# Token scales of a mixture-of-experts stage: worked out around the first expert tile instead of during the second and third

## The chip, the cores and the metric
The kernel runs on one core of a Trainium2 chip. The metric is the device time of one execution in microseconds (us). A core has TensorE (matrix products, PE in the profile), VectorE (DVE), ScalarE (ACT), GpSimd (POOL) and SyncE (SP, which here only issues transfers). Each engine works through its own list in order, and they wait for one another by semaphores.

## What is computed
Three stages in a row, all in float32. The first is a gated recurrent attention over 4 x 768 tokens with 8 heads of 40. The second sends each of the 3072 tokens to one of 8 experts. The third is a gated feed-forward layer. The change lies in the second:

```python
def _moe_ref(x, w_gate, w_output_gate, w1, w2):
    logits = x @ w_gate
    e_idx = np.argmax(logits, axis=1)
    probs = np.exp(logits - logits.max(-1, keepdims=True))
    probs /= probs.sum(-1, keepdims=True) + 1e-09
    gate_w = probs[np.arange(N), e_idx]
    eom = 1.0 / (1.0 + np.exp(-(x @ w_output_gate)))
    for e in range(E):
        mask = e_idx == e
        h = np.maximum(x[mask] @ w1[e], 0.0)
        out[mask] = gate_w[mask, None] * eom[mask, e, None] * (h @ w2[e])
# then: out2 = (sigmoid(out @ w_gate2) * (out @ w_val2)) @ w_out2
```

The factor `gate_w * eom` of a token is its scale. As the chosen expert has the largest logit, `gate_w` is 1 over the sum of exponentials.

## The kernel before
The attention stage leaves the tokens in DRAM sorted by expert (`xs_sorted`), and the logits of both kinds for all tokens in SBUF (`keep.logits`, 128 partitions x 24 x 16). `feed_forward` then has an expert part and a gated part.

The expert part runs over 31 tiles of 128 sorted tokens (28 hold tokens in this input: expert 0 has four tiles, experts 1 to 4 have three each, 5 to 7 four each). Each float32 operand is split into a high part, rounded to the format in which TensorE is fast, and a low part, the rest, and a product is the sum of three. So for every tile TensorE transposes the input (L1461), runs layer 1 (`layer1`, L1472 and L1473), transposes the hidden tile (`h_transposes`, L1481), and runs layer 2 (`layer2`, 24 products, L1489 to L1491). The order is pipelined by hand: step t does h_transposes(t-1), layer1(t), the input transposes of t+1 and layer2(t-1).

ScalarE in step t applies relu to half of the hidden tile (L1212), rounds the next input (`x_high`, L1201), copies the result of t-1 out (L1207, L1208) and rounds the transposed hidden tile (`hh`, L1226, two casts). VectorE in step t applies relu to the other half (L1369), makes the low part of the next input (`x_low`, L1365), and makes the low part of the hidden tile (`hl`, L1380, two). layer2(t) waits for both parts.

GpSimd prepares expert weights in three slots: `split` for one expert waits until the slot is free (for experts 1 and 2 it is at once, for expert 3 when the last tile of expert 0 is through layer 2), issues two small transfers into the slot (L113) and three for the raw weights of the next expert (L93), and makes the high and low parts with two casts (L122) and three subtractions (L130), all from SBUF to SBUF. The low parts for expert 0 are made by VectorE (`first_low_part`, L141). Expert 1's split waits for the last of these. TensorE waits at each step for the weights of its tile's expert.

The token scales and the sorted places are worked out by VectorE in three parts between its other work: `places()` (five small operations and a copy, L1331 to L1337) in step 0, `chosen()` (eight operations on 24 x 8 logits per partition, L1343 to L1351) in step 1, and `scales()` (six on 24 elements, L1356 to L1361) in step 2. Between the last two, ScalarE takes two exponentials (L1220, L1221) in its step 2. The scales are first used by GpSimd after its last expert, in `sorted_tokens`, which sends them with the token numbers to a table in DRAM. Nearly every operation of the three parts is waited for by VectorE itself before the next (`small`), as each reads what the one before wrote.

Of the kernel before, what the change touches and what calls it, by code (L numbers as in the profile page):

```python
# [82 lines left out]
def raw_parts(raw):  # L83

    return (raw[:, 0:KF * F1].rearrange("p (k n) -> p k n", n=F1), raw[REM:P, KF * F1:(KF + 1) * F1],
            raw[:, (KF + 1) * F1:RAW].rearrange("p (k n) -> p k n", n=DM))
# [9 lines left out]
def slot_parts(keep, at):  # L96

    wt = keep.wt
    return dict(hi1=wt[:, bass.ds(at, L1LO)].rearrange("p (k n) -> p k n", n=F1),
                lo1=wt[:, bass.ds(at + L1LO, L1LO)].rearrange("p (k n) -> p k n", n=F1),  # L100
                hi2=wt[:, bass.ds(at + L2HI, FE * DM)].rearrange("p (k n) -> p k n", n=DM),
                lo2=wt[:, bass.ds(at + L2LO, FE * DM)].rearrange("p (k n) -> p k n", n=DM),
                rem_hi=wt[0:REM, bass.ds(at + L1REM, F1)],
                rem_lo=wt[REM:P, bass.ds(at + L1REM, F1)])
# [31 lines left out]
def first_low_part(dve, nc, keep, n):  # L136

    part = slot_parts(keep, 0)
    raw = raw_parts(keep.raw[0])[(0, 2, 1)[n]]
    low, high = ((part["lo1"], part["hi1"]), (part["lo2"], part["hi2"]), (part["rem_lo"], part["rem_lo"]))[n]  # L140
    nc.vector.tensor_tensor(low, raw, high.bitcast(F32), ALU.subtract).then_inc(keep.w_ready, 1)  # L141
# [798 lines left out]
def feed_forward(nc, keep, xs_d, ys_d, tab_d, w1_d, w2_d, wgv_d, wo_d, out_d):  # L940
# [11 lines left out]
    with ExitStack() as stack:  # L952
# [242 lines left out]
        def _(act):  # L1195
# [3 lines left out]
            def x_high(t):  # L1199
                act.wait_ge(xt_done, t + 3)  # L1200
                nc.scalar.copy(xh[:], p_x).then_inc(xh_done, 1)  # L1201

            def result(t, j, i):
                act.wait_ge(l2_done, t + 2)
                act.wait_ge(y_out[j], i * 16 + 16)
                lone(act)
                nc.scalar.copy(y[j][:, 0:DM], p_y).then_inc(y_kept, 1)  # L1207
                nc.scalar.copy(y[j][:, DM:DX], p_y[:, KF * P:DM]).then_inc(y_done, 1)  # L1208

            def step(t, j, i):  # L1210
                act.wait_ge(l1_done, t * 2 + 1)
                nc.scalar.activation(h[:, 0:HW], p_h[0][:], ACT.Relu).then_inc(relu_a, 1)  # L1212
                if isinstance(t, int) and t == LAST:
                    for k in range(KB):
                        gx_high(0, k, 0)
                else:
                    x_high(t + 1)
                if isinstance(t, int) and t == 2:
                    act.wait_ge(shifted_ready, 2)
                    nc.scalar.activation(shifted, shifted, ACT.Exp).then_inc(scale_exps, 1)  # L1220
                    nc.scalar.activation(chosen_gate[:], chosen_gate[:], ACT.Exp, scale=-1.0).then_inc(scale_exps, 1)  # L1221
                if not (isinstance(t, int) and t == 0):
                    result(t - 1, (j + 2) % 3, i)
                for n in range(2):
                    act.wait_ge(th_done, t * 2 + (n + 1))
                    nc.scalar.copy(hh[:, n * FB // 2:(n + 1) * FB // 2, :], p_th[n]).then_inc(hh_done, 1)  # L1226
# [9 lines left out]
            def gx_high(T, k, par):  # L1236
                act.wait_ge(gxt_done, T * KB + (k + 1))
                lone(act)
                nc.scalar.copy(gxh[:, bass.ds(par, 1), k, :].rearrange("p u t -> p (u t)"), x_bank(T, k)[:]).then_inc(gxh_done, 1)
# [30 lines left out]
            for t in range(4):  # L1270
                step(t, t % 3, (t - 1) // 3)
            with act.Fori(1, (MT - 1) // 3 - 1) as i:
                for j in (1, 2, 3):
                    step(i * 3 + j, j % 3, i)
            for t in range(LAST - 2, MT):
                step(t, t % 3, (t - 1) // 3)
# [15 lines left out]
        def _(dve):  # L1292
# [4 lines left out]
            def small(ins):  # L1297

                done[0] += 1
                ins.then_inc(scale_steps, 1)  # L1300
                dve.wait_ge(scale_steps, done[0])
# [27 lines left out]
            def places():  # L1329

                small(nc.vector.tensor_scalar(shift[:], keep.num[:, 0:E - 1, :], -float(REG), None, ALU.add))  # L1331
                small(nc.vector.tensor_tensor(past, keep.pos_all[:].to_broadcast([P, NU, E - 1]),
                                              keep.region[:, 1:E, :].rearrange("p e o -> p o e").to_broadcast([P, NU, E - 1]), ALU.is_ge))
                small(nc.vector.tensor_tensor(past, past, shift[:].rearrange("p e o -> p o e").to_broadcast([P, NU, E - 1]), ALU.mult))
                small(nc.vector.tensor_reduce(moved[:], past, AX.X, ALU.add))
                small(nc.vector.tensor_tensor(moved[:], moved[:], keep.pos_all[:], ALU.add))
                nc.vector.tensor_copy(keep.pos[:], moved[:].rearrange("p u o -> p (u o)"))  # L1337

            def chosen():

                U2 = [P, NU, E]
                lg = keep.logits[:, 1:NU + 1, 0:E]
                small(nc.vector.tensor_reduce(largest[:], lg, AX.X, ALU.max))  # L1343
                nc.vector.tensor_tensor(shifted, lg, largest[:].to_broadcast(U2), ALU.subtract).then_inc(shifted_ready, 1)

                small(nc.vector.tensor_tensor(one, lg, largest[:].to_broadcast(U2), ALU.is_equal))
                small(nc.vector.tensor_tensor(one, one, keep.rank8[:].to_broadcast(U2), ALU.mult))
                small(nc.vector.tensor_reduce(largest[:], one, AX.X, ALU.max))
                small(nc.vector.tensor_tensor(one, one, largest[:].to_broadcast(U2), ALU.is_equal))
                small(nc.vector.tensor_tensor(one, one, keep.logits[:, 1:NU + 1, E:2 * E], ALU.mult))  # L1350
                nc.vector.tensor_reduce(chosen_gate[:], one, AX.X, ALU.add).then_inc(shifted_ready, 1)  # L1351

            def scales():

                dve.wait_ge(scale_exps, 2)
                small(nc.vector.tensor_reduce(sum_exp[:], shifted, AX.X, ALU.add))  # L1356
                nc.vector.tensor_scalar(chosen_gate[:], chosen_gate[:], 1.0, None, ALU.add)
                small(nc.vector.tensor_scalar(sum_exp[:], sum_exp[:], 1e-9, None, ALU.add))
                nc.vector.reciprocal(sum_exp[:], sum_exp[:])
                small(nc.vector.reciprocal(chosen_gate[:], chosen_gate[:]))  # L1360
                nc.vector.tensor_tensor(pay[:, :, 1:2], sum_exp[:], chosen_gate[:], ALU.mult).then_inc(pay_ready, 1)  # L1361

            def x_low(t):
                dve.wait_ge(xh_done, t + 1)
                nc.vector.tensor_tensor(xl[:], p_x, xh[:].bitcast(F32), ALU.subtract).then_inc(xl_done, 1)  # L1365

            def step(t):
                dve.wait_ge(l1_done, t * 2 + 2)
                nc.vector.tensor_scalar(h[:, HW:F1], p_h[1][:], 0.0, None, ALU.max).then_inc(relu_b, 1)  # L1369
                if isinstance(t, int) and t == LAST:  # L1370
                    for k in range(KB):
                        gx_low(0, k, 0)
                else:
                    x_low(t + 1)
                if isinstance(t, int) and t < 3:
                    (places, chosen, scales)[t]()
                for n in range(2):
                    part = slice(n * FB // 2, (n + 1) * FB // 2)
                    dve.wait_ge(hh_done, t * 2 + (n + 1))
                    nc.vector.tensor_tensor(hl[:, part, :], p_th[n], hh[:, part, :].bitcast(F32), ALU.subtract)\  # L1380
                        .then_inc(hl_done, 1)
# [15 lines left out]
            def gx_low(T, k, par):  # L1397
                dve.wait_ge(gxh_done, T * KB + (k + 1))
                nc.vector.tensor_tensor(gxl[:, bass.ds(par, 1), k, :].rearrange("p u t -> p (u t)"), x_bank(T, k)[:],
                                        gxh[:, bass.ds(par, 1), k, :].rearrange("p u t -> p (u t)").bitcast(F32), ALU.subtract)\  # L1400
                    .then_inc(gxl_done, 1)
# [29 lines left out]
            row_places()  # L1431
            x_low(0)
            first_low_part(dve, nc, keep, 1)
            for t in range(4):
                step(t)
            with dve.Fori(1, (MT - 1) // 3 - 1) as i:
# [2 lines left out]
            for t in range(LAST - 2, MT):  # L1439
                step(t)  # L1440
# [271 lines left out]
```

## Time and profile before

| | before |
|---|---|
| median of 3 runs | 903.87 us |
| lowest and highest | 901.81, 905.74 us |
| the profiled execution, its own time | 908.77 us |
| its span | 907.1 us |
| busy TensorE, VectorE, ScalarE, GpSimd | 848.6, 410.5, 280.9, 312.4 us |
| mean granted TensorE clock | 0.981 of full speed |

The span is what the rows of the profile cover. Busy times are sums over one engine; an engine can be busy for little of the span and still be what another waits for in one place. The granted clock is 1.00 for 2.4 GHz and 0.50 for 1.2 GHz. The expert part lies at about 214 to 500 us of the span.

### The profile page before, as it was taken

The page shows a single profiled execution, that of the slowest core. Times are in us where ns is not written, and L with a number is a line of the kernel's source. Part 1 is how long each engine was busy: PE and PEld are TensorE (multiplying, and loading weights), DVE is VectorE, ACT ScalarE, POOL GpSimd, SP SyncE. Part 2 cuts the span into 40 slices and gives each one's busy share as a digit, 9 for nine tenths or more (in the row PEclk, how much of TensorE's full clock was granted, in tenths as well). Part 3 has the DMA queues.
Part 4 walks back from the last instruction along what each step waited for, and adds up shares of the span by engine and source line. Part 5 has one row for each costly group of instructions (what it writes and reads, how often), then busy time and mean ns, then how long its engine had stood idle before and what let it go on. Part 6 is the DMA issues. An engine that isn't in the chain of part 4 may idle for free.

```text
span 907.1 us, 16457 instructions
## 1 busy us (share of the span) xinstructions
PE 848.6 (94%) x4994; PEld 751.6 (83%) x4995; DVE 410.5 (45%) x778; ACT 280.9 (31%) x591; POOL 312.4 (34%) x300
## 2 busy tenths in 40 slices
PE   0999999978599999999999999999999999999996
PEld 0888888865489999998998788888888888888885
DVE  8488888885932232232234554322322323322222
ACT  2434444440123233233323433222222222222221
POOL 8233345433888777787010101101101101100101
PEclk9999999987889999999999999999999999999998
DMA  7444579608556665357220101001001001000000
GB/s 252 124 140 142 155 220 269 191 35 265 166 165 191 182 177 171 92 200 183 53 70 27 44 1 35 30 1 35 29 0 35 29 0 35 29 0 0 30 1 30
DMA packets 46295, 86.89 MB, mean 96 GB/s; under 512 B 6464, under 2 KB 34416, under 8 KB 45488
## 3 DMA queue, kind: packets, MB, share of 16 engines
q0 software_dynamic: 11344, 40.30, 14.7%
q1 hardware_dynamic: 30816, 38.60, 14.0%
q10 hardware_dynamic: 4096, 7.51, 2.7%
q8 instruction: 20, 0.33, 0.2%
q14 instruction: 19, 0.16, 0.1%
HBM read 69.84 MB, written 16.34 MB: 95 GB/s over the span
## 4 chain that ended last, share of the span: by engine, by line
PE 73%; issue 2%; DVE 1%; ACT 0%; POOL 0%; DMA 0%; POOLq 0%; SPq 0%; ACTq 0%; DVEq 0%
PE bank L1530 28%; PE bank L1472 11%; PE bank L1544 5%; PE bank L1546 5%; PE bank L1545 5%; PE bank L1489 4%; PE bank L1491 4%; PE bank L1490 4%; PE bank L1481 3%; PE bank L1473 2%; PE bank L1461 1%; PE bank L1517 1%; PE bank L1572 0%; POOL out L1112 0%; DMA ys_sorted<-ey 0%
## 5 line engine op out<-in xcount | busy, mean ns | idle before, releaser
L1530 PE MATMUL bank<-wt 128*128 (+1 forms) x1152 | 274.9, 391 | 1.8 <-DVE eh L1423 1.1
L1530 PEld LDWEIGHTS bank<-wt 128*128 128x128 f32 x1152 | 213.2, 188 | 43.6 <-DVE eh L1423 1.5
L1423 DVE TENSOR_TENSOR eh<-bank,sg 128x512 f32<-128x512 f32 x72 | 49.8, 691 | 214.8 <-PE bank L1530 193.1
L1106 POOL TENSOR_TENSOR yg<-yg,order 128x384 f32<-128x384 f32 x24 | 20.4, 871 | 224.4 <-DMA yg<-ys_sorted 224.3
L1472 PE MATMUL bank<-wt,exh 128*128 (+1 forms) x310 | 94.7, 403 | 1.7 <-DVE exl L1365 1.7
L1489 PE MATMUL bank<-wt,ehh 128*128 x248 | 80.5, 324 | 13.4 <-issue 11.6
L130 POOL TENSOR_TENSOR wt<-raw,wt 128x2048 f32 (+2 forms) x21 | 88.8, 4231 | 5.0 <-POOL wt L122 3.7
L1544 PE MATMUL bank<-wt,ehh 128*128 128x320 f32 x288 | 90.0, 312 | 0.6 <-DVE ehl L1425 0.6
L1546 PE MATMUL bank<-wt,ehl 128*128 128x320 f32 x288 | 89.0, 309 | 0.0
L1545 PE MATMUL bank<-wt,ehh 128*128 128x320 f32 x288 | 88.9, 309 | 0.0
L1263 ACT CAST ehh<-eh 128x512 fp32r<-128x512 f32 x72 | 44.6, 619 | 142.3 <-DVE eh L1423 142.3
L1380 DVE TENSOR_TENSOR ehl<-bank,ehh 128x512 fp32r<-128x512 f32 x62 | 39.9, 686 | 107.2 <-ACT ehh L1226 107.2
L1260 ACT ACTIVATE sg<-bank 128x512 f32<-128x512 f32 x72 | 43.1, 598 | 140.5 <-PE bank L1530 140.4
L1112 POOL DMA_INDIRECT out<-ey,order x12 | 11.8, 986 | 193.4 <-ACT ey L1250 191.6
L1491 PE MATMUL bank<-wt,ehl 128*128 x248 | 77.7, 313 | 0.0
L1490 PE MATMUL bank<-wt,ehh 128*128 x248 | 77.7, 313 | 0.0
L1425 DVE TENSOR_TENSOR ehl<-eh,ehh 128x512 fp32r<-128x512 f32 x72 | 49.9, 693 | 49.4 <-ACT ehh L1263 49.4
L1472 PEld LDWEIGHTS bank<-wt,exh 128*128 128x128 f32 x310 | 56.7, 191 | 12.6 <-issue 2.3
L1489 PEld LDWEIGHTS bank<-wt,ehh 128*128 128x128 f32 x248 | 47.7, 192 | 13.9 <-issue 13.9
L1544 PEld LDWEIGHTS bank<-wt,ehh 128*128 128x128 f32 x288 | 54.1, 188 | 3.0 <-ACT ehh L1263 0.8
L1545 PEld LDWEIGHTS bank<-wt,ehh 128*128 128x128 f32 x288 | 54.1, 188 | 2.2
L584 ACT ACTIVATE wgt<-p_d 128x384 f32<-128x384 f32 (+1 forms) x72 | 32.8, 455 | 71.2 <-PE p_d L828 32.9
(237 smaller groups left out, 1459.4 us busy)
## 6 DMA issues: line engine op xcount, KB each, us to landing
raw<-in_w POOLq DMA_DIRECT2D x7, 1280.0 KB, 12.2
raw<-in_w POOLq DMA_DIRECT2D x7, 1024.0 KB, 7.2
kv<-in_kv ACTq DMA_DIRECT2D x20, 320.0 KB, 3.5
yg<-ys_sorted SPq DMA_DIRECT2D x24, 192.0 KB, 2.9
ktk<-in_k SPq DMA_DIRECT2D x24, 180.0 KB
qs<-in_q SPq DMA_DIRECT2D x24, 180.0 KB
wt<-in_w POOLq DMA_DIRECT2D x16, 256.0 KB, 4.3
xin<-xs_sorted SPq DMA_DIRECT2D x21, 192.0 KB, 4.3
```

The costliest lines, as they stand in the source:

```text
L130: nc.gpsimd.tensor_tensor(dst, raw, high.bitcast(F32), ALU.subtract).then_inc(keep.w_ready, 1)
L1263: nc.scalar.copy(ghh[f % 2], gt[f % 2]).then_inc(ghh_done, 1)
L1423: nc.vector.tensor_tensor(gt[f % 2], p_v[:], sg[f % 2][:], ALU.mult).then_inc(gt_done, 1)
L1425: nc.vector.tensor_tensor(ghl[f % 2], gt[f % 2], ghh[f % 2].bitcast(F32), ALU.subtract).then_inc(ghl_done, 1)
L1472: nc.tensor.matmul(p_h[n][:], lhs, wt[:, bass.ds(at + (col + n * HW), HW)], start=(i == 0), stop=False)
L1489: nc.tensor.matmul(p_y, hh[:, f, :], wt[:, bass.ds(at + (L2HI + f * DM), DM)], start=(f == 0), stop=False)
L1490: nc.tensor.matmul(p_y, hh[:, f, :], wt[:, bass.ds(at + (L2LO + f * DM), DM)], start=False, stop=False)
L1491: last = nc.tensor.matmul(p_y, hl[:, f, :], wt[:, bass.ds(at + (L2HI + f * DM), DM)], start=False, stop=(f == FB - 1))
L1530: last = nc.tensor.matmul(to[:], w, x, start=(i == 0), stop=(i == len(pairs) - 1))
L1544: nc.tensor.matmul(p_o[b], ghh[f % 2][:, tok], oh[:, f, :], start=(f == 0), stop=False)
L1545: nc.tensor.matmul(p_o[b], ghh[f % 2][:, tok], ol[:, f, :], start=False, stop=False)
L1546: last = nc.tensor.matmul(p_o[b], ghl[f % 2][:, tok], oh[:, f, :], start=False, stop=(f == GB - 1))
```

## The change
`chosen()` moves ahead of VectorE's step 0, behind the last `first_low_part`. `scales()` moves from step 2 to step 0, behind `places()`. ScalarE's two exponentials move from its step 2 to its step 0. Nothing is added or removed.

```diff
@@ act, step @@
-                if isinstance(t, int) and t == 2:
+                if isinstance(t, int) and t == 0:
                     act.wait_ge(shifted_ready, 2)
                     nc.scalar.activation(shifted, shifted, ACT.Exp).then_inc(scale_exps, 1)
                     nc.scalar.activation(chosen_gate[:], chosen_gate[:], ACT.Exp, scale=-1.0).then_inc(scale_exps, 1)
@@ dve, step @@
                     x_low(t + 1)
-                if isinstance(t, int) and t < 3:
-                    (places, chosen, scales)[t]()
+                if isinstance(t, int) and t == 0:
+                    places()
+                    scales()
                 for n in range(2):
@@ dve @@
             row_places()
             x_low(0)
             first_low_part(dve, nc, keep, 1)
+            chosen()
             for t in range(4):
                 step(t)
```

## Rows read from the trace of the kernel before

**Rows 1.** TensorE's timeline: start, duration (us), engine, line, tiles, count, idle time before.
```profile
231.00 0.49 PE L1461 MATMUL bank<-identf,sg 128*128 128x128 f32 x3
231.24 0.39 PE L1489 MATMUL bank<-wt,ehh 128*128 x1
...
234.84 1.03 PE L1481 MATMUL bank<-identf,eh 128*128 128x128 f32 x8
...
239.36 0.49 PE L1461 MATMUL bank<-identf,xin 128*128 128x128 f32 x3
251.41 0.63 PE L1489 MATMUL bank<-wt,ehh 128*128 x1 [11.56 <-issue]
...
257.76 1.04 PE L1481 MATMUL bank<-identf,eh 128*128 128x128 f32 x8
...
267.16 1.18 PE L1472 MATMUL bank<-wt,exh 128*128 x4
```
**Rows 2.** Stretch of the second tile's layer 2: busy us by engine, granted clock, DMA.
```profile
251.40:257.40 6.00, 5.99 (x22) 5.99 (x23) 2.06 (x8) 0.00 (x0) 5.19 (x7) 0.50 0.78 196
```
**Rows 3.** VectorE's timeline of steps 0 to 2.
```profile
219.59 2.82 DVE L141 TENSOR_TENSOR wt<-raw,wt 128x2560 fp32r<-128x2560 f32 x1
225.50 0.69 DVE L1369 TENSOR_SCALAR eh<-bank 128x512 f32<-128x512 f32 x1 [3.09 <-PE bank L1473]
...
228.41 1.28 DVE L1380 TENSOR_TENSOR ehl<-bank,ehh 128x512 fp32r<-128x512 f32 x2
231.20 0.69 DVE L1369 TENSOR_SCALAR eh<-bank 128x512 f32<-128x512 f32 x1 [1.51 <-PE bank L1473]
...
232.89 3.92 DVE L1344 TENSOR_TENSOR yg<-logits,largest 128x192 f32<-128x192 f32 x1
236.73 0.35 DVE L1346 TENSOR_TENSOR yg<-logits,largest 128x192 f32<-128x192 f32 x1
237.11 4.17 DVE L1347 TENSOR_TENSOR yg<-yg,rank 128x192 f32<-128x192 f32 x1
...
249.93 1.28 DVE L1380 TENSOR_TENSOR ehl<-bank,ehh 128x512 fp32r<-128x512 f32 x2
...
252.19 0.34 DVE L1356 TENSOR_REDUCE sum_exp<-yg 128x24 f32<-128x192 f32 x1
...
253.38 0.18 DVE L1361 TENSOR_TENSOR pay<-sum_exp,chosen_gate 128x24 f32<-128x24 f32 x1
```
**Rows 4.** GpSimd's timeline of its first turns.
```profile
224.58 1.08 POOL L113 DMA_DIRECT2D wt<-in_w  x2 [8.03 <-issue]
229.81 1.89 POOL L122 CAST wt<-raw 128x2048 f32 x1 [4.15 <-DMA raw<-in_w]
231.98 4.60 POOL L130 TENSOR_TENSOR wt<-raw,wt 128x2048 f32 x1 [0.28 <-POOL wt L122]
236.54 2.18 POOL L93 DMA_DIRECT2D raw<-in_w  x3
238.72 2.33 POOL L122 CAST wt<-raw 128x2560 f32 x1
241.32 5.57 POOL L130 TENSOR_TENSOR wt<-raw,wt 128x2560 f32 x1 [0.27 <-POOL wt L122]
247.08 2.33 POOL L130 TENSOR_TENSOR wt<-raw,wt 64x1024 f32 x1 [0.19 <-POOL wt L130]
251.72 1.15 POOL L113 DMA_DIRECT2D wt<-in_w  x2 [2.31 <-issue]
...
275.69 1.16 POOL L113 DMA_DIRECT2D wt<-in_w  x2 [2.92 <-PE bank L1491]
```
**Rows 5.** ScalarE's timeline: the casts of the first two tiles, the second exponential.
```profile
226.26 1.26 ACT L1226 CAST ehh<-bank 128x512 fp32r<-128x512 f32 x2
...
235.58 1.10 ACT L1226 CAST ehh<-bank 128x512 fp32r<-128x512 f32 x2
...
250.32 0.21 ACT L1221 ACTIVATE chosen_gate<-chosen_gate 128x24 f32<-128x24 f32 x1
```

## The prediction
> **What bounds the kernel now.** I read the timeline of TensorE where VectorE does the work that the change moves, then VectorE, GpSimd and ScalarE in that same stretch, and at last GpSimd's later turns. By the table above the profiled execution has a span of 907.1 us and took 908.77 us in all, so 1.7 us lie around the span, and the median of the runs shown is 903.87 us, 4.9 us below it. I work out a difference in the profile and take it off the median.
>
> TensorE's timeline shows one large hole. The first step's second layer runs from 231.24 to the next transposes at 234.84, so the 24 products take 3.60 us. One tile later the same work should follow the three input transposes of 239.36 in the same way: 0.24 us after their start (231.00 to 231.24), at 239.60. It starts at 251.41, after 11.56 us of idle time put down to "issue", and the next transposes start only at 257.76 [rows 1]. So the products took 6.35 us instead of 3.60: the window over them shows a granted clock of 0.50, TensorE's lower level of 1.2 GHz, after that idle time [rows 2]. The label "issue" names nobody, but the code does: layer2(1) waits for the low halves of the hidden tile (L1380), and VectorE starts these two at 249.93, 1.28 us for both, so they end at 251.21, 0.20 us before TensorE moves [rows 3]. They are late because chosen() stands ahead of them in VectorE's order.
>
> In chosen(), operations with two inputs in SBUF and 192 elements take 3.92 and 4.17 us (L1344, L1347), while one of the same size (L1346) took 0.35 us. The long ones end with GpSimd's work: L1344 at 236.81, just behind L130's end at 236.58, and L1347 at 241.28, just behind the cast's end at 241.05. L1346 fell between L130's end and the cast. So the seven instructions from 232.89 to the start of L1380 at 249.93 take 17.0 us, because such an operation of VectorE and GpSimd's casts and subtractions don't run side by side [rows 3, 4].
>
> **chosen() ahead of step 0.** Free of GpSimd, one of its steps costs the 0.38 us between the starts of L1346 and L1347. There are eight instructions: six that are waited for at 0.38, L1344 at about 0.28 (not waited for, and the next starts about 0.1 us before its end), and the last, a reduction of 192 elements like L1356 (0.34 us) [rows 3]: 6 x 0.38 + 0.28 + 0.35 = 2.91 us with the end rounded up. It starts where L141 ends, at about 222.35, so it would end at 225.26. VectorE's next instruction, L1369, starts at 225.50 after an idle time of 3.09 us [rows 3]. The cover is TensorE's first layer, and 0.24 us of it are left. Without the cover each further us would pass to L1369, to the low part of the next input behind it, and so to layer1(1).
>
> Is GpSimd quiet there? L113 issues two transfers from 224.58 to 225.66, and the cast waits for the raw weights until 229.81 [rows 4]. In the code GpSimd can't pass its wait on L141's signal, so no cast can start before L113 is done. Of the four two-input operations only the last, L1350, comes near: it starts 2.91 - 0.35 - 0.38 = 2.18 us into the part, at 224.53, and ends at 224.88. Does issuing transfers block such an operation? L1346 (236.73 to 237.08) and L1361 (253.38 to 253.56) ran at full pace while GpSimd was issuing; L1347 started in the same issue at 237.11 and was not let go [rows 3, 4]. From below this costs nothing; from above L1350 is held as L1347 was (last rival). I take nothing, by the two free ones.
>
> **Exponentials in step 0.** ScalarE's two come ahead of the casts of hh. They follow chosen(), whose end is about L1380's start at 249.93, and the second ends at 250.53: 0.6 us at most for both. The casts start at 226.26 now and would start at 226.86 at the latest, and chosen() is done by then [rows 3, 5]. The first reader of hh is VectorE's L1380, which is late anyway (next), so this costs nothing; uncovered it would be 0.6 us.
>
> **scales() behind places() in step 0.** places() stays where it is and ends with the start of L1380 at 228.41. scales() takes from 252.19 to 253.38 plus 0.1 us: 1.29 us. So its last operation, L1361, would run from 229.60 to 229.79, and the two L1380 from 229.70 or 229.79 to 231.07 at most. The next work of VectorE is due at 231.20 [rows 3], and layer2(0) at 231.24 [rows 1]. With the 0.20 us of signal seen above, TensorE could start at 231.27: 0.03 us lost at most. This cover is thin; without it each us is lost on TensorE's path.
>
> The end of L1361 is 0.02 us ahead of the cast at 229.81. Should the cast start first, L1361 waits for 1.89 us of it, until 231.70: the L1380 end at 231.9 + 1.28 = 233.18 and TensorE starts at 233.38 instead of 231.24. That is 2.1 us lost. It is the second case below.
>
> The Trainium skill's page "SBUF — State Buffer", section "Who interferes with whom", says that a VectorE instruction with two SBUF inputs and a GpSimd instruction that reads SBUF shut each other out, and that whichever starts first keeps the other waiting for the whole instruction; by that rule, with which L1344 at 3.92 us agrees, the order of L1361 and the cast decides between 891.4 and 889.4 us, which speaks against the change. The same section says that such an instruction doesn't collide with a GpSimd instruction that only writes SBUF, and infers that issuing transfers is one of these: by it L1350 costs nothing, where L1347's row would allow the last rival; the trace agrees with it in two cases of three.
>
> **What is gained.** With chosen() out of step 1, hl(1) follows ScalarE's casts, which end at 236.68 [rows 5], by one L1380 of 0.64 us: about 237.4, over 2 us before it is needed. So layer2(1) starts at 239.60: 251.41 - 239.60 = 11.81 us. Without the idle time ahead of it the products run at 2.4 GHz as the first 24 did: 6.35 - 3.60 = 2.75 us. Together 14.56 us. scales() in step 2 gave its 1.3 us to nobody, because its step had VectorE waiting afterwards; removing it gains nothing more. No DMA is moved, and SP's queue is not touched. GpSimd waits for the scales only in sorted_tokens(), after its last expert.
>
> **Who is late next.** Tile 4 needs expert 1's weights (expert 0 has four tiles: the third turn of GpSimd, at 275.69, waits for the fourth second layer). It starts layer 1 at 267.16 [rows 1], then at 252.60. The weights are made when the last L130 ends, 247.08 + 2.33 = 249.41 [rows 4]: 3.2 us to spare. Later turns: the first turn's work from its first cast on, the three L93 among it, lasts from 229.81 to 249.41, 19.6 us; L113 adds 1.15 ahead of it and 2.31 pass between turns. So a turn takes 23.1 us when nothing else holds GpSimd, and the turn after that of 251.72 could start at 274.8; the trace has 275.69, released by TensorE [rows 4]. It becomes GpSimd's own pace, but three tiles take TensorE 25.1 us (three times the 8.36 from 231.00 to 239.36 [rows 1]), so GpSimd gains 2 us on it in each turn and the margin grows. So the 14.56 us reach the end. **Sum:** -14.56 + 0 to 0.03; 903.87 - 14.5 = 889.4 us; a profiled execution like this one would go from 908.77 to 894.2.
>
> **Rivals.**
> 1. *Forecast*: 889.4 us. For it: both covers hold by the rows, if by 0.24 and 0.02 us. Chance 0.52.
> 2. *L1361 caught by the cast* (or L1350 by L113's issue for 0.8 us, which pushes L1361 into the same cast; the price is the same, since hl(0) then ends with the cast too). Net -14.56 + 2.1 = -12.4: 891.4 us; if the 1.8 us of idle time brought the clock down again, 2.75 more: 894.2. For it: a margin of 0.2 us between the start of L1361 and a cast whose time is set by a transfer. Against it: the order in this trace. Chance 0.34.
> 3. *A later wait takes part*: expert 1's weights come over 3.2 us later than now, because VectorE's operations now hold GpSimd. Each us above that is lost: with 5 us, 1.8 us lost and 891.2 us. Against it: VectorE's operations here are of 0.35 us, and GpSimd is idle for 4 us before its cast. Chance 0.06.
> 4. *The change does not do what it says*: layer2(1) was held by something else that ends at 251.2 as well. ScalarE's casts for it had ended at 236.68 [rows 5], and L1380 ends 0.20 us ahead of TensorE's start. 903.9 us, chance 0.03.
> 5. *Slower*: issuing transfers holds VectorE's two-input operations as the cast does. L1350 must then start after L113, and it starts 0.05 us ahead of it (224.53 against 224.58); that is the point that decides. It would be kept, as L1347 was, until the cast ends at 231.70, L1369 starts at 232.4, places() meets L130 until 236.6 and then the issue and cast until 241.1, and L1361 meets L130 until 246.9. hl(0) ends at 248.3 and TensorE starts layer2(0) at 248.5 instead of 231.24, 17.3 us lost, and then runs it at the lower clock, 2.75 more. Net +5.5: 909.4 us. Against it: L1346 and L1361 ran free beside issues. Chance 0.03; some 0.02 is left for what I don't see.
>
> **Numbers.** The runs of before reach 2 us to either side of their median. Around the first case that is 887.4 to 891.4, and around the second up to 893.4, or 894.2 with the clock. The range 886.5 to 894.5 holds these and leaves out the last two cases. A change under 0.5% (4.5 us) could not be told from none: faster by more has the first three cases, 0.93; within 0.5%, 0.04; slower, 0.03.
>
> **What the profile after should show.** TensorE: layer2(1) starts 0.24 us after its transposes, no idle time above 2 us until tile 4, and a granted clock near 1.00 in it. VectorE: L1344 to L1350 at 0.35 us each, ahead of the first L1369; L1369 still released by TensorE. L1361 of 0.18 us says the first case, one of about 2 us says the second. GpSimd: its first L113 of a turn behind its own work, not released by TensorE for three or four turns. What would make me wrong: L1350 or L1361 several us long, or a wait on the weights at tile 4.

## The result and the profile after

| | before | after |
|---|---|---|
| median | 904.81 us (4 runs) | 893.71 us (4 runs) |
| lowest and highest | 901.81, 906.06 us | 893.50, 899.45 us |
| profiled execution, its span | 908.77, 907.1 us | 899.45, 897.8 us |
| mean granted clock in it | 0.981 | 0.988 |

The ratio is 0.9897 (95% interval 0.985 to 0.9945): 1.0% faster, about 9.3 us. It compares the means, 904.37 and 895.10 us; the medians are 11.1 us apart. I had forecast 14.5 us, 1.6%, which lies outside the interval. Applied to the 903.87 us of the forecast the ratio gives 894.6 us, where I had 889.4 and a range up to 894.5. The median of 893.71 us does lie in that range, but in the part that was there for losses that did not occur, so this is luck. Two more sets of the same kernel gave 0.9921 (0.9885 to 0.9957) and 0.9892 (0.9839 to 0.9945); only the lower end of the last one reaches 1.6%. All ratios leave out executions more than 1.5% above the fastest of their kernel. The way was right and the size was not.

In the changed kernel the lines of the tensor block stand two lower (layer 2 is L1491, the hidden transposes L1483, layer 1 L1474, the input transposes L1463), and the low halves are L1381. In the experiments below lines shift by a few more. TensorE's timeline after:

```profile
223.24 1.16 PE L1474 MATMUL bank<-wt,exh 128*128 128x512 f32 x4 [1.37 <-DVE exl L1365]
...
229.38 1.09 PE L1483 MATMUL bank<-identf,eh 128*128 128x128 f32 x8 [1.90 <-issue]
...
242.70 0.49 PE L1463 MATMUL bank<-identf,xin 128*128 128x128 f32 x3
242.95 0.39 PE L1491 MATMUL bank<-wt,ehh 128*128 x1
...
246.55 1.03 PE L1483 MATMUL bank<-identf,eh 128*128 128x128 f32 x8
...
255.95 1.17 PE L1474 MATMUL bank<-wt,exh 128*128 x4
```

The hole of 11.56 us [rows 1] is gone: layer2(1) starts 0.25 us after the transposes, and its products take 3.60 us. From the start of the first tile's layer 1 to that of tile 4 it was 267.16 - 219.94 = 47.22 us and is 255.95 - 223.24 = 32.71 us, so 14.51 us less in this pair of profiles, where my sum had 14.56. The whole span fell by 9.3 only: the attention stage ended 3.3 us later in this execution (layer 1 starts at 223.24 against 219.94), and 1.55 us went at the end of the expert part. There TensorE idled 1.83 us ahead of the last layer 2 in both. After it the clock fell in this execution, and the gated part's products (L1532) followed 6.06 us behind the start of layer 2 instead of 4.51. The window shows the granted clock of 0.57 (in the profile of before it stayed at 1.00 from 497 to 502 us):

```profile
486.65 0.41 PE L1491 MATMUL bank<-wt,ehh 128*128 x1 [1.83 <-DVE ehl L1381]
```
```profile
487.00:491.00 4.00, 4.00 (x19) 4.00 (x18) 1.67 (x3) 0.00 (x0) 0.00 (x0) 0.57 0.01 4
```

The columns of this row are those of [rows 2]. VectorE's timeline after, to be read against [rows 3]:

```profile
222.89 2.81 DVE L141 TENSOR_TENSOR wt<-raw,wt 128x2560 fp32r<-128x2560 f32 x1
...
226.00 0.36 DVE L1344 TENSOR_TENSOR yg<-logits,largest 128x192 f32<-128x192 f32 x1
...
227.84 0.36 DVE L1350 TENSOR_TENSOR yg<-yg,logits 128x192 f32<-128x192 f32 x1
228.23 0.35 DVE L1351 TENSOR_REDUCE chosen_gate<-yg 128x24 f32<-128x192 f32 x1
228.50 0.68 DVE L1369 TENSOR_SCALAR eh<-bank 128x512 f32<-128x512 f32 x1
...
232.33 0.18 DVE L1361 TENSOR_TENSOR pay<-sum_exp,chosen_gate 128x24 f32<-128x24 f32 x1
232.43 1.28 DVE L1381 TENSOR_TENSOR ehl<-bank,ehh 128x512 fp32r<-128x512 f32 x2
234.19 0.69 DVE L1369 TENSOR_SCALAR eh<-bank 128x512 f32<-128x512 f32 x1 [0.48 <-PE bank L1475]
```

Every operation of chosen() has its free duration. The first L1369 has no wait behind its name: VectorE came to it late. And GpSimd's timeline after, against [rows 4]:

```profile
227.89 1.08 POOL L113 DMA_DIRECT2D wt<-in_w  x2 [7.39 <-issue]
235.18 1.89 POOL L122 CAST wt<-raw 128x2048 f32 x1 [6.20 <-DMA raw<-in_w]
...
252.55 2.40 POOL L130 TENSOR_TENSOR wt<-raw,wt 64x1024 f32 x1 [0.19 <-POOL wt L130]
...
280.43 1.16 POOL L113 DMA_DIRECT2D wt<-in_w  x2 [2.11 <-issue]
```

L1361 ends 2.7 us ahead of the cast, so the margin was not the 0.02 us that I had worked out from the profile before: the raw weights landed later against VectorE's work. Expert 1's weights were done at 254.95, 1.0 us ahead of tile 4. The turn of 280.43 follows GpSimd's own work and not TensorE.

### The profile page after: what moved, and what is told of

Same layout as the page of the kernel before. It is cut to its first block, busy times and chain, and to the rows that moved or that the text cites. A ratio compares the mean times of both kernels' runs of the same rounds, so it can differ in the third digit from the quotient of the medians.

```text
span 897.8 us, 16457 instructions
## 1 busy us (share of the span) xinstructions
PE 849.6 (95%) x4994; PEld 752.4 (84%) x4995; DVE 395.3 (44%) x778; ACT 281.1 (31%) x591; POOL 312.9 (35%) x300
## 4 chain that ended last, share of the span: by engine, by line
PE 73%; DVE 1%; issue 1%; POOL 0%; ACT 0%; DMA 0%; POOLq 0%; SPq 0%; ACTq 0%; DVEq 0%
PE bank L1532 29%; PE bank L1474 11%; PE bank L1548 5%; PE bank L1546 5%; PE bank L1547 5%; PE bank L1491 4%; PE bank L1493 4%; PE bank L1492 4%; PE bank L1483 3%; PE bank L1475 2%; PE bank L1463 1%; PE bank L1519 1%; PE bank L1574 0%; POOL out L1112 0%; DMA ys_sorted<-ey 0%
## 5 line engine op out<-in xcount | busy, mean ns | idle before, releaser
L1532 PE MATMUL bank<-wt 128*128 (+1 forms) x1152 | 274.9, 391 | 1.8 <-DVE eh L1424 1.1
L1532 PEld LDWEIGHTS bank<-wt 128*128 128x128 f32 x1152 | 213.3, 188 | 43.6 <-DVE eh L1424 1.5
L1474 PE MATMUL bank<-wt,exh 128*128 (+1 forms) x310 | 93.6, 399 | 1.4 <-DVE exl L1365 1.4
L130 POOL TENSOR_TENSOR wt<-raw,wt 128x2048 f32 (+2 forms) x21 | 89.1, 4241 | 5.0 <-POOL wt L122 3.7
L1381 DVE TENSOR_TENSOR ehl<-bank,ehh 128x512 fp32r<-128x512 f32 x62 | 39.9, 686 | 109.5 <-ACT ehh L1226 109.5
L1491 PE MATMUL bank<-wt,ehh 128*128 x248 | 79.9, 322 | 1.8 <-DVE ehl L1381 1.8
L1474 PEld LDWEIGHTS bank<-wt,exh 128*128 128x128 f32 x310 | 55.9, 188 | 11.6 <-issue 1.6
L1546 PEld LDWEIGHTS bank<-wt,ehh 128*128 128x128 f32 x288 | 54.1, 188 | 3.0 <-ACT ehh L1263 0.8
L1547 PEld LDWEIGHTS bank<-wt,ehh 128*128 128x128 f32 x288 | 54.1, 188 | 2.2
L831 PE MATMUL p_s<-qd,ktk 120*128 120x384 f32 x144 | 55.6, 468 | 0.0
## 6 DMA issues: line engine op xcount, KB each, us to landing
raw<-in_w POOLq DMA_DIRECT2D x7, 1280.0 KB, 12.3
```

The lines of the kernel that those rows point to most:

```text
L130: nc.gpsimd.tensor_tensor(dst, raw, high.bitcast(F32), ALU.subtract).then_inc(keep.w_ready, 1)
L831: nc.tensor.matmul(p_s[j][:, 0:w, :], ktk[b][0:w * DH, g, :], qd[b][0:w * DH, g * SG:g * SG + w, :], start=True, stop=True)\
L1474: nc.tensor.matmul(p_h[n][:], lhs, wt[:, bass.ds(at + (col + n * HW), HW)], start=(i == 0), stop=False)
L1491: nc.tensor.matmul(p_y, hh[:, f, :], wt[:, bass.ds(at + (L2HI + f * DM), DM)], start=(f == 0), stop=False)
L1532: last = nc.tensor.matmul(to[:], w, x, start=(i == 0), stop=(i == len(pairs) - 1))
L1546: nc.tensor.matmul(p_o[b], ghh[f % 2][:, tok], oh[:, f, :], start=(f == 0), stop=False)
```

## The experiments

My first theory was that the hole has one size and the missing 5 us are scatter. The second was that its size differs between executions; I first put this down to the start of GpSimd's first cast alone. Each set of experiments shares one chip and its runs of the kernel before.

**before_again**: the kernel before, unchanged.

> The kernel of before, unchanged, for a second profile of it. Theory 1 (the hole ahead of the second tile's layer 2 has one size, set by chosen() being held by GpSimd): idle time of 11.6 us within 0.5 and the lower clock over all of the 24 products, as before. Theory 2 (the hole's size follows the time at which GpSimd's first cast starts, that is the landing of the raw weights, so that the one profile showed one value of several): another size, equal to the start of the cast plus 21.6 us less the time at which TensorE would go on; 8 to 14 us. The times are those of before under both.

Its profiled execution took 901.34 us. TensorE's hole is half as large:

```profile
218.26 1.45 PE L1472 MATMUL bank<-wt,exh 128*128 128x512 f32 x4 [1.37 <-DVE exl L1365]
...
244.00 0.63 PE L1489 MATMUL bank<-wt,ehh 128*128 x1 [5.86 <-issue]
...
259.57 1.17 PE L1472 MATMUL bank<-wt,exh 128*128 x4
```

So the hole has no single size, and my second theory's numbers missed too: it had 8 to 14 us, and TensorE going on 21.6 us behind the first cast in every execution, as in [rows 1, 4]. Here it is 5.86 us and 13.85 us.

VectorE's timeline and then GpSimd's in this execution say why:

```profile
231.18 1.07 DVE L1344 TENSOR_TENSOR yg<-logits,largest 128x192 f32<-128x192 f32 x1
232.17 0.34 DVE L1346 TENSOR_TENSOR yg<-logits,largest 128x192 f32<-128x192 f32 x1
232.55 4.64 DVE L1347 TENSOR_TENSOR yg<-yg,rank 128x192 f32<-128x192 f32 x1
...
237.61 4.05 DVE L1349 TENSOR_TENSOR yg<-yg,largest 128x192 f32<-128x192 f32 x1
241.70 0.36 DVE L1350 TENSOR_TENSOR yg<-yg,logits 128x192 f32<-128x192 f32 x1
```
```profile
230.15 1.89 POOL L122 CAST wt<-raw 128x2048 f32 x1 [6.15 <-DMA raw<-in_w]
232.32 4.66 POOL L130 TENSOR_TENSOR wt<-raw,wt 128x2048 f32 x1 [0.28 <-POOL wt L122]
236.93 2.19 POOL L93 DMA_DIRECT2D raw<-in_w  x3
239.11 2.33 POOL L122 CAST wt<-raw 128x2560 f32 x1
241.71 5.83 POOL L130 TENSOR_TENSOR wt<-raw,wt 128x2560 f32 x1 [0.27 <-POOL wt L122]
```

Here L1344 starts 1.03 us behind the first cast's start and meets the rest of that cast. L1347 meets the first L130, L1349 the second cast, and L1350 slips ahead of the large L130 by 0.01 us. In [rows 3, 4] L1344 started 3.08 us behind the cast, so each operation met the next instruction of GpSimd: L1344 the first L130, L1347 the second cast, L1349 the large L130 and L1350 the last one. Two microseconds of difference in phase (in where VectorE's operations fall against GpSimd's) moved the end of chosen() from 12.3 to 20.2 us behind the cast (242.44 and 250.01). From layer 1 of tile 0 to that of tile 4 this execution takes 41.31 us, not 47.22; nearly all of that lies in the one step with the hole. All 81 executions of the kernel before in the four sets lie between 899.6 and 913.8 us: 36 below 904 (median 901.4) and 45 above (median 908.5).

**after_again**, and later **after_third**: the changed kernel, unchanged.

> The changed kernel, unchanged, timed against the kernel before in five rounds. Theory 1: 14.5 us faster (ratio 0.984), the 11 us seen so far being scatter. Theory 2: 10 to 12 us faster (0.987 to 0.989). In its profile both expect chosen() at 0.35 us each operation; if layer 1 of the first tile runs at the full clock, VectorE's L1369 comes 1.5 us late, and if at the lower clock it is not late.

> The changed kernel once more, on the chip of the next two, so that they can be compared with it. From the two sets so far: 0.988 to 0.992 of the kernel before, most executions at 893.4 to 896 us and a quarter near 899.4.

Medians 894.93 and 895.23 us, with the ratios above; the profiled ones took 893.80 and 893.38 us. The first theory had 14.5 us and the second 10 to 12 us for after_again (a ratio of 0.987 to 0.989). The means there are 8.5 us apart and the ratio of 0.9921 is 0.8%, so both were too high. After_third is within what was expected. Both need 33.23 us from tile 0 to tile 4, and L1369 waits 0.2 us for TensorE in both:

```profile
224.44 0.69 DVE L1369 TENSOR_SCALAR eh<-bank 128x512 f32<-128x512 f32 x1 [0.19 <-PE bank L1475]
```
```profile
218.91 1.42 PE L1474 MATMUL bank<-wt,exh 128*128 128x512 f32 x4 [1.37 <-DVE exl L1365]
...
252.14 1.17 PE L1474 MATMUL bank<-wt,exh 128*128 x4
```

Against before_again that is 8.1 us gained, and the spans (899.7 and 892.2) differ by 7.5. The five profiles of the two kernels, cut at layer 1 of tile 0 and of tile 4, in us:

| | before | before_again | after | after_again | after_third |
|---|---|---|---|---|---|
| up to tile 0 | 219.9 | 218.3 | 223.2 | 218.9 | 218.5 |
| tile 0 to tile 4 | 47.2 | 41.3 | 32.7 | 33.2 | 33.2 |
| from tile 4 on | 639.9 | 640.1 | 641.9 | 640.1 | 640.1 |

The change acts in the middle row only. Of 18 executions of the changed kernel six took 899.3 us or more, the rest 893.4 to 895.9. The one of the six that was profiled, the first, owes its 5.6 us over after_again to the first and the last row. Why its attention stage ended later was not looked into.

**chosen_only**: the exponentials and scales() stay in step 2.

```diff
-                if isinstance(t, int) and t == 0:
+                if isinstance(t, int) and t == 2:
                     act.wait_ge(shifted_ready, 2)
...
                 if isinstance(t, int) and t == 0:
                     places()
+                if isinstance(t, int) and t == 2:
                     scales()
```

> Only chosen() moves ahead of step 0; the exponentials and scales() stay in step 2. If the whole gain comes from chosen() (both theories), it is as fast as the changed kernel within 0.5 us. If scales() in step 0 costs something by coming between places() and the low halves, this one is faster by up to 2 us.

897.79 us, ratio 0.9932 (0.9903 to 0.9962), so 2.9 us behind after_again by the medians and 2.2 by the means, where both theories had no difference; the intervals of the two ratios overlap. Its profile (902.63 us, the slowest of its twelve) needs 37.05 us from tile 0 to tile 4, 3.8 us more than after_again. VectorE's timeline of step 2 and GpSimd's instruction beside it:

```profile
245.34 5.62 DVE L1357 TENSOR_SCALAR chosen_gate<-chosen_gate 128x24 f32<-128x24 f32 x1
...
251.58 1.92 DVE L1361 TENSOR_TENSOR pay<-sum_exp,chosen_gate 128x24 f32<-128x24 f32 x1
```
```profile
245.21 5.71 POOL L130 TENSOR_TENSOR wt<-raw,wt 128x2560 f32 x1 [0.27 <-POOL wt L122]
```

scales() is held too, by a single-input operation on 24 elements as well, once the hole no longer pushes it to a quiet place. Behind it TensorE idles 2.60 us. Moving scales() and the exponentials as well is worth 2 to 4 us by these figures.

**psum_inputs**: the order of before; chosen() reads a copy of the logits and keeps `one` in a free PSUM bank (PSUM is the memory that the kernel's matrix products go to, `bank` in the rows; its other tiles lie in SBUF).

```diff
+        lgp = bank[0][:, 0:NU * E].rearrange("p (u e) -> p u e", e=E)
+        one = bank[0][:, NU * E:2 * NU * E].rearrange("p (u e) -> p u e", e=E)
...
+                small(nc.vector.tensor_copy(lgp, lg))
-                nc.vector.tensor_tensor(shifted, lg, largest[:]...
+                nc.vector.tensor_tensor(shifted, lgp, largest[:]...
```

> The order of before, with chosen() in step 1, but the logits are copied to a free PSUM bank and one also lies there, so that none of the two-input operations has both inputs in SBUF. If the two SBUF inputs are what GpSimd's work shuts out, the five operations take 0.3 to 0.5 us each beside the same casts and subtractions, the hole is gone, and the kernel is as fast as the changed one or up to 1.5 us faster, as nothing delays L1369 of step 0. If it is the place (step 1) or another cause of delay, the operations stay at 2 to 5 us and the time at that of before.

897.90 us, ratio 0.9931 (0.9903 to 0.996). VectorE in step 1, and GpSimd beside it:

```profile
232.89 0.36 DVE L1346 TENSOR_TENSOR yg<-bank,largest 128x192 f32<-128x192 f32 x1
...
234.75 0.37 DVE L1352 TENSOR_TENSOR bank<-bank,logits 128x192 f32<-128x192 f32 x1
```
```profile
231.47 1.89 POOL L122 CAST wt<-raw 128x2048 f32 x1 [6.14 <-DMA raw<-in_w]
233.63 4.61 POOL L130 TENSOR_TENSOR wt<-raw,wt 128x2048 f32 x1 [0.28 <-POOL wt L122]
```

In the old place, beside the same casts and subtractions, the operations run free and the hole in step 1 is gone. So it was the two inputs in SBUF, not the place. Nor was it the output: L1346 still writes to SBUF and runs free beside the cast. I had expected the time of the changed kernel or less, and it is 3.0 us above after_again: in step 2 L1359 (1.88 us) and L1363 (5.34 us) of scales() are held, and TensorE idles 2.25 us. The spread shrinks as well: the 12 executions lie within 3.5 us, the 31 of before on this chip within 13.0. This suggests that most of the spread of before comes with the operations of chosen() being held.

**psum_all**: psum_inputs, with the gate's scale and the sum of exponentials in PSUM too.

```diff
+        chosen_gate, sum_psum = (bank[1][:, n * NU:(n + 1) * NU]... for n in range(2))
```

> The order of before, with the inputs of chosen() in PSUM as in psum_inputs and those of scales() as well, so that nothing of either can be shut out by GpSimd. In psum_inputs and chosen_only the profile shows scales() in step 2 held for 7 us (L1357 and L1361) and TensorE idle for 2.3 to 2.6 us behind it. If this is what these two lack against the changed kernel, this one is 3 us faster than they are: as fast as the changed kernel, a ratio of 0.989 to 0.991. If the rest of their loss has another cause, it stays at 0.993.

895.10 us, ratio 0.9874 (0.9824 to 0.9924). VectorE's part beside GpSimd's second cast:

```profile
239.82 0.19 DVE L1359 TENSOR_SCALAR bank<-bank 128x24 f32<-128x24 f32 x1
...
240.65 0.18 DVE L1363 TENSOR_TENSOR pay<-sum_exp,bank 128x24 f32<-128x24 f32 x1
```
```profile
238.74 2.33 POOL L122 CAST wt<-raw 128x2560 f32 x1
```

All operations are free, and tile 0 to tile 4 takes 32.70 us in the order of before. The ratio is a little below the 0.989 to 0.991 expected, which the interval includes. What the change gains by moving the work is gained by changing where its inputs lie, as far as sets on different chips can be compared.

**six_before**: six reductions more ahead of chosen() in step 1 of the kernel before (`small(nc.vector.tensor_reduce(largest[:], lg, AX.X, ALU.max))` six times).

> The kernel of before with six reductions of 192 elements (2.3 us) more ahead of chosen() in step 1, so that its two-input operations meet GpSimd's turn 2.3 us later. If the hole follows from which of GpSimd's instructions each of them meets (theory 2), L1344 then meets the first L130 instead of the cast, L1347 the second cast, L1349 the large L130 and L1350 the last one; layer2(1) starts 21.6 us behind the first cast instead of 13.9 in the execution with the small hole, so 2.3 us of work cost up to 7.7 us there and nothing where the hole was large already: slower by 4 to 7 us at the median, and all executions in the upper group of times. If the hole has one size and moves with the work, it is 2.3 us slower in all.

909.69 us against 906.39, ratio 1.0035 (1.0001 to 1.0069). All 12 executions lie from 908.4 to 913.8, while the fastest of before on this chip took 900.5. VectorE, then TensorE:

```profile
237.98 3.92 DVE L1344 TENSOR_TENSOR yg<-logits,largest 128x192 f32<-128x192 f32 x1
...
242.21 4.15 DVE L1347 TENSOR_TENSOR yg<-yg,rank 128x192 f32<-128x192 f32 x1
...
246.78 5.41 DVE L1349 TENSOR_TENSOR yg<-yg,largest 128x192 f32<-128x192 f32 x1
252.22 2.49 DVE L1350 TENSOR_TENSOR yg<-yg,logits 128x192 f32<-128x192 f32 x1
```
```profile
256.49 0.63 PE L1492 MATMUL bank<-wt,ehh 128*128 x1 [13.87 <-issue]
```

The first cast started at 234.91, and TensorE goes on 21.58 us behind it, as forecast, and L1344 and L1347 take what they took in [rows 3]. The fastest execution is 7.9 us slower than the fastest of before for 2.3 us of work; a hole of one size would have moved it by 2.3. By these times the small hole no longer occurs (the only profile is of the slowest of the twelve). The median rose by 3.3 us, below the 4 to 7 expected; 16 of the 23 executions of before on this chip were in the upper group already.

**eight_more**: the changed kernel with eight such reductions ahead of chosen().

> The changed kernel with eight reductions (3.0 us) more ahead of chosen(). My prediction had 0.24 us of cover left there and the end of L1361 close to GpSimd's first cast. So L1369 of step 0 comes 2.8 us late, and L1357 or L1361 meets the cast or L130 and is held for 2 to 5 us more: 4 to 8 us slower than the changed kernel. If the cover is thicker than I read, 0 to 2 us.

904.39 us, ratio 0.9958 (0.9917 to 0.9998) where the three sets of the changed kernel have 0.9892 to 0.9921: 3.4 to 6.0 us slower by these, where 4 to 8 were expected, with executions from 896.9 to 916.1. The only trace is of the slowest, 916.05 us. In it L1336 of places() takes 4.29 us, L1357 3.96 and L1361 5.22, each beside one of GpSimd's. So 3 us later, the moved work can be back in the same collisions. How far this holds for the faster executions is not shown.

**chosen_halves**: the changed kernel with the first four operations of chosen() between row_places() and x_low(0), and the other four in its new place.

> The changed kernel with the first four operations of chosen() ahead of x_low(0), where VectorE idles 1.2 to 2.6 us for the first input, and the other four where chosen() stands. In the profile of the changed kernel whose first layer ran at the full clock, L1369 came 1.5 us late behind chosen(); in the other it did not. If that is a loss of its own, this kernel gains up to 1.5 us in such executions and nothing to 0.4 us loss in the others: 0 to 1 us faster than the changed kernel. If x_low(0) is held up by more than it waited for before, it is slower by 0.5 us.

895.16 us, ratio 0.9864 (0.9816 to 0.9913) on the chip of psum_all, where the changed kernel itself was not run; a gain of 0 to 1 us over it can't be told. L1369's counterpart waits 1.55 us for TensorE, so chosen() no longer delays it. Its trace (898.18 us, the slowest of six) has my second case. VectorE, GpSimd and TensorE:

```profile
229.41 1.87 DVE L1362 TENSOR_TENSOR pay<-sum_exp,chosen_gate 128x24 f32<-128x24 f32 x1
```
```profile
229.34 1.89 POOL L122 CAST wt<-raw 128x2048 f32 x1 [3.74 <-DMA raw<-in_w]
```
```profile
232.71 0.41 PE L1493 MATMUL bank<-wt,ehh 128*128 x1 [1.40 <-issue]
```

The cast started 0.07 us ahead of the operation, and layer2(0) starts 1.89 us behind its transposes instead of 0.24: 1.65 us lost, where I had 2.1.

**after_scales_psum** (the changed kernel with the PSUM tiles of psum_all for scales()) and **halves_psum** (chosen_halves with them).

> The changed kernel with the scale of the gate and the sum of exponentials in a free PSUM bank, so that no operation of scales() has both inputs in SBUF and no single-input one runs from SBUF to SBUF on them. In the profile of chosen_halves, L1361's counterpart met the first cast, was held for 1.9 us and TensorE waited behind it. If the changed kernel has this in some executions (my second case), this one is 0 to 1 us faster at the mean; if it is rare, the same within 0.5 us.

> chosen_halves and the PSUM inputs of scales() together: neither the late L1369 nor a held operation is left in the first two steps. If both matter, 1 to 2 us faster than the changed kernel at the mean, and the fastest of all; if the spread of the changed kernel comes from other places (the attention stage, the clock), the same within 0.5 us.

895.38 and 895.85 us beside 895.23 for the changed kernel on that chip, all three with fastest executions of 893.3 to 893.4 us. No gain is seen here, where up to 2 us had been hoped for, and no version is shown to beat the changed kernel.

**probe**: the changed kernel with three multiplications of 192 elements, both inputs in SBUF, in each VectorE step.

```diff
+                    for n in range(3):
+                        nc.vector.tensor_tensor(probe[:], keep.logits[:, 1:NU + 1, 0:E], keep.logits[:, 1:NU + 1, E:2 * E], ALU.mult).then_inc(probed, 1)
+                        dve.wait_ge(probed, t * 3 + (n + 1))
```

> The changed kernel with three more multiplications of 192 elements, both inputs in SBUF, each waited for, in every VectorE step behind x_low. They sample GpSimd's phases. If only GpSimd's instructions that read SBUF shut such an operation out, every probe of much over 0.35 us ends just behind a cast or a subtraction of GpSimd that had started before it, and those beside transfer issues alone (the last issues of weights and the 24 indirect ones to the token table) take 0.35 us. If issuing transfers holds them too, some of these take 1 us or more. The held ones delay the low halves and so TensorE: 20 to 60 us slower in all.

910.94 us in its one execution, so 16 us slower than after_third's median, less than the 20 to 60 expected. Of 90 probes the median is 0.358 us and the longest 5.75. Two places of VectorE's timeline, and GpSimd's instructions there:

```profile
237.49 4.44 DVE L1379 TENSOR_TENSOR probe<-logits 128x192 f32<-128x192 f32 x1
...
301.43 1.13 DVE L1379 TENSOR_TENSOR probe<-logits 128x192 f32<-128x192 f32 x3
```
```profile
237.19 2.18 POOL L93 DMA_DIRECT2D raw<-in_w  x3
239.37 2.34 POOL L122 CAST wt<-raw 128x2560 f32 x1
...
301.31 2.19 POOL L93 DMA_DIRECT2D raw<-in_w  x3
```

Three probes beside the issue of 301.31 run free, and so do three at 409.30 and three at 417.67 beside indirect issues (1.13 us for three in each place). The one that starts 0.30 us into the issue of 237.19, which stands between a subtraction and a cast, is held until that cast's end at 241.71.

## Why the prediction was wrong in size

**What was right.** TensorE waited for hl(1), and hl(1) for chosen(); psum_inputs shows that the holds by GpSimd, and not the amount of work, made it late. The new place of chosen() is quiet. The step with the hole fell from 22.92 us (layer 1 at 235.63 and 258.55) to 8.37 or 8.38 in the three profiles of the changed kernel: 14.5 us, where the term was 14.56. The last rival did not come about, but it was not tested here either: L1350 starts 0.05 us ahead of L113, as forecast, where the rival had it start behind. The free probes beside issues speak against it.

**The step that failed** is in the first part: "I work out a difference in the profile and take it off the median." The profiled execution of before was 4.9 us over that median, and its hole was one of at least two sizes. The term "Together 14.56 us" fits an execution with the large hole and was mis-sized for the median, which executions with the small one pull down: against before_again the same step gives 17.04 - 8.38 = 8.66 us. Over the stretch from tile 0 to tile 4 it is 8.1 us, the spans of that pair differ by 7.5 us, and the sets by 0.8 to 1.1%. The forecast's other figure, 894.2 us for "a profiled execution like this one", took the term off the execution that it was read from, and is near the 893.4 to 895.9 us of most executions of the changed kernel. The signs were in the rows I had: the holds end at GpSimd's instructions, so their sum moves in steps of 2 to 6 us with the phase between the two engines, and GpSimd's phase hangs on a transfer. How often each hole occurs was not measured, as only profiled executions show it; the two groups of times, 7 us apart, fit stretches 5.9 us apart, which is argued and not shown.

**A small term put at 0.03 us.** In the changed kernel the step from tile 1 to tile 2 takes 8.73 us in the first profile, 9.01 and 8.99 in the others, against 8.39 before: 0.3 to 0.6 us lost. In after_again TensorE idles 0.40 us ahead of the hidden transposes at 234.35, put down to "issue". The profiles of after_scales_psum and halves_psum, which also have scales() and the exponentials in step 0, show it (9.01 and 8.99 us), and chosen_only and psum_all (8.40 and 8.41 us) do not. Its cause stays open.

**The covers.** "0.24 us of it are left" for chosen() held in the two later profiles (L1369 waited 0.17 and 0.19 us). In the first, layer 1 of tile 0 ran at the upper clock (granted 1.00, where before had 0.68), and took 3.75 us instead of 5.35. There VectorE came late to L1369 by about 1.3 us. So of the 1.6 us that the clock gave, all but 0.3 went into the wait of 1.90 us ahead of the transposes that follow L1369 (layer 1 of tile 1 starts 6.99 us behind that of tile 0, against 7.30). These 0.3 us and the 0.3 lost in the next step cancel, which is why the whole stretch of this pair came so near to 14.56.

**scales() in step 2** "gave its 1.3 us to nobody". That held only as long as the hole was there. chosen_only shows that without the hole these operations meet GpSimd and cost 2 to 4 us, which moving them saves. Before_again, with the small hole, already has L1357 at 2.58 us and L1361 at 1.95. My sum was not changed by this, but a change that moved chosen() alone would have been forecast wrongly.

**The second case** (L1361 and the cast) exists, by chosen_halves, at 1.65 us. None of the three profiles of the changed kernel has it, and after_scales_psum, which excludes it, is not faster. My chance of 0.34 was read from a margin of 0.02 us in one execution; the three of the changed kernel had 1.6 to 2.7 us. Over all fourteen profiles the cast starts 9.8 to 12.3 us behind the start of the last L141, and in the changed kernel L1361 starts 9.4 to 10.0 us behind it. So the case needs an early cast, as chosen_halves had, and executions of the changed kernel that were not profiled may have it.

**Tile 4's weights** were in time by 1.0 us in the first profile and by 2.1 and 1.9 in the others, not the 3.2 forecast, as the raw weights landed later against the first tile. In none was there a wait.

## What to carry to other kernels

Where a stall is made of waits for another engine's whole instructions, its size comes in steps with the phase between the two. Set the profiled execution's time against the median before its stall is taken as the gain, and work the stall out for the other phases too. If small VectorE operations must run beside GpSimd's, put one of two inputs, or the tile of a single-input one, in PSUM (for the latter, result and input both lay there): here this removed the same stall without moving anything.

## What the runs showed of the hardware

- An operation of 24 elements from SBUF to SBUF with one input (TENSOR_SCALAR, 0.18 us alone) was held 5.62 us beside a GpSimd subtraction (chosen_only); reductions were not: L1343 took 0.34 us beside the first cast in before_again (230.80).
- Issuing transfers does not by itself hold a two-input operation (three free probes at 301.43, six more beside indirect issues). In the one issue between a subtraction and a cast, an operation was held from 0.30 us into it, 1.9 us before the cast's recorded start, and in the profile of before one that started 0.19 us into it ran free [rows 3, 4]. Why the hold begins before the cast is recorded stays open.
- After the same idle time of 1.83 us TensorE's granted clock fell in one of the five profiles of the two kernels (0.57 over 487 to 491 us) and stayed at 1.00 in the others, a difference of 1.55 us.
